# Attention: the third of nine groups of transposed P copied out of PSUM by ScalarE in place of VectorE

### What is the reference?

```python
mask = q_assign[:, :, :, None] == k_assign[:, :, None, :]      # cluster of q == cluster of k
scores = scale * np.matmul(q, k.transpose(0, 1, 3, 2))         # 2 x 8 heads, 768 x 768, depth 64
scores = np.where(mask, scores, -1000000000.0)
scores = scores - np.max(scores, axis=-1, keepdims=True)
attn = np.exp(scores)
attn = attn / (np.sum(attn, axis=-1, keepdims=True) + 1e-09)
attn_out = np.matmul(attn, v)
# then two MLPs on the 1536 tokens:
x = ((x @ w1) * (x @ w2)) @ w3 @ w_out                          # 512 -> 1024 -> 1024 -> 512
h = x @ w_in                                                    # 512 -> 2048
out = (h * np.clip(h + 3.0, 0.0, 6.0) / 6.0) @ w_out2           # 2048 -> 512
```

### What was edited?

One group of the nine, number 2, leaves VectorE's list and joins ScalarE's. ScalarE's set is then groups 2, 4, 7 and 8.

```diff
-DVE_GROUPS = (0, 1, 2, 3, 5, 6)
+DVE_GROUPS = (0, 1, 3, 5, 6)
```

### What did one profiled run look like?

The page is one execution under the profiler, slowest core; times in us unless marked ns, Lnnn a source line. Parts: engine busy times, 40 slices in busy tenths (PEclk is TensorE's granted clock), DMA queues, the critical chain, the costliest instruction groups (busy, mean ns, idle before and its releaser), DMA issues.

```text
span 707.0 us, 12650 instructions
## 1 busy us (share of the span) xinstructions
PE 696.5 (99%) x4451; PEld 617.5 (87%) x4451; DVE 528.4 (75%) x774; ACT 406.3 (57%) x786; POOL 392.5 (56%) x404
## 2 busy tenths in 40 slices
PE   8999999999999999999999999999999999999998
PEld 6787676776767676999999999999999999999998
DVE  6228787878878796677997777878988487875684
ACT  6316566656665575444545544577776587875551
POOL 5954553453354465897978995847672445531000
PEclk9999999999999999999999999999999999999999
DMA  8646765665566413545257535277653579899404
GB/s 287 190 114 190 199 131 130 164 165 139 138 157 153 97 30 95 185 161 131 49 134 210 181 88 149 73 176 178 161 111 103 157 206 227 183 258 228 133 16 134
DMA packets 65582, 106.30 MB, mean 150 GB/s; under 512 B 12016, under 2 KB 44272, under 8 KB 63984
## 3 DMA queue, kind: packets, MB, share of 16 engines
q1 hardware_dynamic: 51552, 79.75, 39.2%
q0 software_dynamic: 5760, 20.97, 15.9%
q10 hardware_dynamic: 8208, 4.77, 2.4%
HBM read 67.67 MB, written 21.54 MB: 126 GB/s over the span
## 4 chain that ended last, share of the span: by engine, by line
PE 79%; DVE 9%; issue 4%; ACT 3%; POOL 3%; DMA 1%; SPq 0%; ACTq 0%; POOLq 0%; DVEq 0%
PE ps L1661 17%; PE ps L1663 16%; PE ps L1662 16%; PE ps L1789 9%; PE ps L1775 9%; PE ps L1763 5%; PE ps L1765 4%; DVE pair L1519 2%; DVE g_lo L1525 2%; POOL b_lo L735 1%; DVE part L1500 1%; PE ps L1730 1%; DMA wo_raw<-in_wo 1%; DVE neg_max L1379 1%; ACT b_hi L1051 1%
## 5 line engine op out<-in xcount | busy, mean ns | idle before, releaser
L735 POOL TENSOR_TENSOR b_lo<-stage,b_hi 128x512 fp32r<-128x512 f32 x66 | 84.6, 1282 | 61.9 <-ACT b_hi L1051 61.9
L1379 DVE TENSOR_REDUCE neg_max<-ps 128x1 f32<-128x768 f32 x96 | 91.2, 951 | 23.8 <-PE ps L1765 23.6
L956 ACT ACTIVATE probs<-ps,neg_max 128x768 f32<-128x768 f32 x96 | 86.9, 905 | 32.8 <-DVE neg_max L1379 31.6
L1661 PE MATMUL ps<-b_hi,o_hi 128*128 128x256 f32 x336 | 95.1, 283 | 0.3 <-DVE o_lo L1537 0.3
L1663 PE MATMUL ps<-b_hi,o_lo 128*128 128x256 f32 x336 | 95.0, 283 | 0.0
L1662 PE MATMUL ps<-b_lo,o_hi 128*128 128x256 f32 x336 | 95.0, 283 | 0.0
L1775 PEld LDWEIGHTS ps<-ident,probs 128*128 128x128 f32 x576 | 65.2, 140 | 18.9 <-issue 8.3
L1775 PE MATMUL ps<-ident,probs 128*128 128x128 f32 x576 | 79.3, 276 | 0.0
L1450 DVE COPY probs_t<-ps 128x512 f32<-128x512 f32 x96 | 63.9, 682 | 16.5 <-PE ps L1775 16.2
L1537 DVE TENSOR_TENSOR o_lo<-pair,o_hi 128x768 fp32r<-128x768 f32 x56 | 55.0, 996 | 22.1 <-ACT o_hi L1175 21.8
L1500 DVE TENSOR_TENSOR part<-part,ps 128x384 f32<-128x384 f32 x96 | 52.4, 548 | 24.4 <-PE ps L1663 16.7
(11 more groups left out here) (143 smaller groups left out, 1910.1 us busy)
## 6 DMA issues: line engine op xcount, KB each, us to landing
qk_ops<-qk_split SPq DMA_DIRECT2D x32, 384.0 KB, 5.6
pair<-pair POOLq DMA_DIRECT2D x32, 384.0 KB, 6.8
stage<-in_w SPq DMA_DIRECT2D x46, 256.0 KB, 3.5
w_sum<-in_wq SPq DMA_DIRECT2D x32, 256.0 KB, 3.9
stage<-in_wq SPq DMA_DIRECT2D x28, 256.0 KB, 2.9
qk_raw<-in_qk SPq DMA_DIRECT2D x16, 384.0 KB, 4.9
qk_ops<-qk_split SPq DMA_DIRECT2D x32, 192.0 KB, 5.1
sum_in<-w_sum SPq DMA_DIRECT2D x16, 384.0 KB, 4.3
```

Of the source, the lines that this page charges most:

```text
L735: nc.gpsimd.tensor_tensor(b_lo[n % 2][:, cols], stage[n % 2][:, cols], b_hi[n % 2][:, cols].bitcast(F32), ALU.subtract).then_inc(s_lo[half ...
L956: nc.scalar.activation(probs[g % PROBS][:].rearrange("p (a b) -> p a b", a=2), scores[g % 2], ACT.Exp, bias=neg_max[:, g:g + 1], scale=1.0 ...
L1379: nc.vector.tensor_reduce(neg_max[:, g:g + 1], scores[g % 2], AX.XY, ALU.max, negate=True).then_inc(s_max, 1)
L1661: nc.tensor.matmul(psum, w_hi, m_hi, start=start, stop=False, skip_group_check=read_between)
```

### How long did it take before?

| what | value |
|---|---|
| median of 3 runs | 708.65 us (708.37 to 708.76) |
| the profiled execution | 708.84 us, span 707.0 us |
| PE busy | 696.5 us (99%) |
| DVE busy | 528.4 us (75%) |
| ACT busy | 406.3 us (57%) |
| POOL busy | 392.5 us (56%) |
| granted TensorE clock, mean | 0.999 of full speed |
| PE's share of the chain that ended last | 79% |
| copies of `probs_t` | DVE 96, mean 682 ns; ACT 48, 576/587/602 ns min/median/max |

### What did the forecast say?

The prediction took TensorE to bound attention; sixteen units times 1.1 us of TensorE standing is 17.6 us, added to 708.65 for about 726.3 us, range 720.5 to 731, with slower by over 0.2% given 0.95.

### Did it help?

Run time went up by 3.7%.

The changed kernel took 733.53 us (median of 6 runs, 732.25 to 738.74) beside 708.26 us for the kernel before (median of 6, 707.78 to 708.76): 25.3 us longer, ratio 1.0367 with a 95% interval of 1.0347 to 1.0387. That is above the upper end of the range, 731. The profiled execution took 732.25 us, with a span of 730.4 us and a mean granted clock of 0.995.

A forecast was written before the change was run, and what follows sets the result against it.

The forecast's parts named there:

- TensorE bounds attention, and taking a copy off VectorE frees nothing by itself: Attention, 120 to 160 us: TensorE busy all 40.00 us, VectorE 32.04, ScalarE 24.72; 0.59 us more on ScalarE would fit.
- The copy holds back exp(s + 3), and TensorE waits for it: Each attention unit: score(s + 5) starts at about 144.6 instead of 143.50, 1.1 us; sixteen units make 17.6 us.
- Nothing later in the unit gives this back: Rest of each attention unit: TensorE has no idle time to close there, so the 1.1 us stays in full.
- The last two units lose some tenths more: Last attention units, without hot or columns between the scores: may lose some tenths of a microsecond more.
- I expect no second stall: Later in each unit: exp(s + 4) and exp(s + 5) keep their distance to the scores needing them; no further loss.
- The strongest way to the other side: First and last units: lighter VectorE shortens row maxima, late exponential hides; about 707 us; faster by over 0.2%: chance 0.02.

### Why was the prediction wrong?

The prediction had the direction and one of two mechanisms: 17.6 us forecast, 25.3 us measured. What it missed is the main cause. In ScalarE's list a DMA issue, the store of the softmax reciprocals, also stands behind the new copy and its wait, and through SyncE's list it holds back the loads that the scores need: with that store alone put ahead of the copy, the kernel took 719.45 us for 733.53. The number came nearer than the account deserves, because two errors partly cancel: the mechanism that was foreseen was put at 17.6 us and cost 10.7, and the one that was not foreseen made the other 14 to 15.

**TensorE bounds attention, and taking a copy off VectorE frees nothing by itself: right.** TensorE was busy for all of a 40 us stretch before. With the copy on ScalarE but placed behind the exponential, where ScalarE is idle, and the store put back, the kernel took 707.17 us beside 708.71, a ratio of 0.9977 whose interval (0.9952 to 1.0002) takes in no change. ScalarE does the same 16 copies there, so the added work is not what costs. In its trace a unit is about 0.1 us shorter than before, too little for the interval to establish.

**The copy holds back exp(s + 3), and TensorE waits for it: right in mechanism, too large in size.** The copy can't start before slot s+1 is transposed, and the exponential stands behind it; I worked out 1.1 us a unit, 17.6 us in all. With the store put back and only this left, the kernel took 719.45 us beside 708.71: 10.7 us, 0.67 a unit, and the trace shows units of 14.58 us for 13.87. Two parts of the term were mis-sized. The path from the start of the transposes to score(s + 5) took 2.50 us, and I had put it at 2.74 (144.6 less 141.86): the exponential starts 0.50 us behind the start of the copy and not 0.6, and with its accumulator read, which overlaps its end, it takes 0.99 us and not 1.1. And 0.16 us come back: before, the next transposes waited in twelve units, 0.17 us on average, for VectorE's read of the cluster columns, and after the change they don't. They don't either in a kernel that only makes ScalarE wait there and leaves VectorE all its copies, so the later score(s + 5) is enough to cover that read. "Nothing later in the unit gives this back" was therefore not quite so. The last two units lose some tenths more, as I had said: TensorE's waits are 0.93 and 1.34 us there, for 0.64 in an ordinary unit. That kernel with the wait but not the copy ahead of the exponential took 710.56 us, with units of 14.03 us: most of the 0.7 is the copy's own time in front of the exponential, not ScalarE's early stop.

**"I expect no second stall": this step failed, and it is the main cause of the miss.** The prediction followed what stands behind the copy in ScalarE's list only as far as the exponentials. Directly behind it stands a DMA issue, the store of the softmax reciprocals. After the change it is issued 3.1 us behind the unit's first P times V in place of 0.2 us ahead of it. SyncE works its list in order: it waits for that store to land, spreads the reciprocals, and only then issues the mask rows, without which a head's first scores can't start; TensorE reaches them first at the second head of each pair, once in two units. In the trace the store at 135.47 us leads to score at 147.43 us, after TensorE has waited for 1.75 us, and that unit takes 16.6 us for 13.9 before. Six such waits, of 0.21 to 2.25 us, sum to 8.7 us. The Trainium skill's page "DMA: Bandwidth & Descriptors" (Anatomy of one DMA — SWDGE (gpsimd) path) says, in a section on DMAs that GpSimd issues, that DMA engines don't wait on semaphores and that the wait is made by the issuing sequencer ahead of dispatch. The trace agrees for SyncE: it has issued its operand loads by 136.29 us, its next issue starts at 141.07, 5.6 us behind the store, and the mask rows, which need nothing of the store, stand behind that.

Four kernels show that this is the cause. The changed kernel with the store alone put ahead of the copy took 719.45 us, 14 less than 733.53. The changed kernel with the mask rows issued ahead of the reciprocals, the store as late as ever, took 721.37 us. The kernel before, with nothing but the store made late, took 732.34 us beside 708.71, nearly as long as the whole change. And with the mask rows issued first, that one took 712.77 us beside 709.20.

**The two costs don't add.** The late exponential alone costs 10.7 us and the late store alone 23.6, both together 25.3, 9 us less than the sum. The traces give part of the reason. From the issue of the late store to the moment when TensorE is ready for the second head's first score (its start less its wait) there are 10.2 us in all six places of the changed kernel. With the store alone late the units are shorter, and there are 9.5 to 9.9 us in five of the six. The way from the store to that score takes 10.4 to 12.5 us in the first and 10.2 to 14.5 in the second, and what it takes beyond the room is TensorE's wait: 8.7 us in all with both, 12.7 with the late store alone. Another 2.5 us is TensorE's busy time at a lower clock, told next. How much of the difference in the way is chance is open, as each trace is one execution. So which of the two is "worth more" depends on which is taken away first; taking the late store away gives 14.1 us, and taking the late exponential away and leaving the store late gives next to nothing (732.34 us for 733.53).

**Part of the time is clock.** The prediction counted waits only. After the change TensorE's busy time is 5.6 us longer for the same instructions, at a mean granted clock of 0.995; with only the store late it is 8.1 us, at 0.988; with the store put first it is 0.8 us, at 1.000.

**The strongest way to the other side, a time near 707 us by a lighter VectorE in the first and last units with the late exponential hidden, didn't happen**: TensorE waits 0.62 to 0.64 us for that exponential in the ordinary units. The kernel with the copy behind the exponential comes to 707.17 us, but by another way, as nothing is late there, and isn't told apart from the kernel before.

### What carries over to other kernels?

When work is added to an in-order list at a point where it must wait, everything behind that point inherits the wait: follow each of the entries behind it, and the DMA issues first, since they take no busy time and a page of busy shares doesn't show them. A DMA issue that is late is followed on into the list of whoever waits for its landing, to the loads behind that wait that have nothing to do with it. Here the fix was to put the new work behind the entries that were ready earlier, and the order of two issues in SyncE's list was worth as much as the copy's place: with the store late, issuing the mask rows first took 12.2 us off the changed kernel (733.53 to 721.37), and with the store in front, putting the copy behind the exponential took off 12.3 (719.45 to 707.17).

### What did the runs show of the hardware?

The granted clock of TensorE fell after the longest single waits in attention and not after the shorter ones. The stretches of the kernel after around two of them:

```profile
core 0: us, PE busy (x) PEld busy (x) DVE busy (x) ACT busy (x) POOL busy (x), PEclk, DMA share, GB/s
85.20:87.30 2.10, 2.10 (x10) 1.79 (x10) 1.06 (x2) 0.13 (x1) 1.93 (x4) 0.62 0.87 294
...
208.10:210.00 1.90, 0.00 (x0) 0.00 (x0) 1.25 (x3) 1.90 (x5) 0.73 (x1) 1.00 0.29 52
210.00:211.70 1.70, 1.44 (x10) 1.35 (x10) 0.47 (x1) 0.08 (x1) 1.53 (x4) 1.00 1.04 262
211.70:215.70 4.00, 4.00 (x15) 1.31 (x14) 1.09 (x2) 0.00 (x0) 0.45 (x2) 0.57 1.00 235
```

```profile
211.78 3.85 PE L1789 MATMUL ps<-probs_t,v_raw 128*64 128x384 f32 x12
```

TensorE was idle for 2.21 us up to 210.26, worked some 1.5 us at full clock, and then had 0.57 of it over 4.00 us, which is mostly the lower of its two levels, 1.2 GHz for 2.4: the group of P times V took 3.85 us for 2.16. So a wait of 2.2 us cost about 1.7 us more after it had ended. The wait of 2.25 us from 82.85 was followed by a lower clock sooner, within a microsecond of the restart at 85.10 (0.62 over the first row above), and the group of P times V behind it took 2.98 us. Those of 1.75 us (147.43) and 1.86 us (176.82) were not followed by one: those stretches show 1.00. Other kernels agree. With only the store late TensorE waited once for 4.95 us, once for 3.48 and once for 2.19:

```profile
86.80 0.98 PE L1765 MATMUL ps<-qk_ops 128*128 128x384 f32 x2 [4.95 <-issue]
...
241.70 0.58 PE L1765 MATMUL ps<-qk_ops 128*128 128x384 f32 x2 [2.19 <-issue]
...
243.23 3.85 PE L1791 MATMUL ps<-probs_t,v_raw 128*64 128x384 f32 x12
```

After the two longest the clock was at the lower level from the first matmul on (0.98 us for a pair of score matmuls that takes 0.58 at full clock), after the one of 2.19 us again only at the P times V behind it. In the kernel with the copy behind the exponential a wait of 2.33 us was followed by the lower level too. The page "TensorE: Matmul & The Clock Gate" of the Trainium skill (What's actually happening) says that the throttled clock is the default and that activity releases it; the trace agrees in so far as the drops follow idle time of TensorE, though after waits of 2.2 to 2.3 us they come 0.6 to 1.7 us behind the restart. The lower clock also goes with the wider spread of the changed kernel's times, 732.25 to 738.74 us with mean clocks of 0.992 to 0.998; that the clock makes all of that spread wasn't tested.

The way from the issue of the small store of the reciprocals to the next issue that waits for it took 5.6 us in the unit shown (135.47 to 141.07), where the median landing of this store is 3.2 us and its longest 6.6 (3.1 and 7.6 in the kernel before). It is issued while SyncE is still issuing loads of operands; whether those are what slows it wasn't tested.
